# Attention with pooled queries, routed experts and a gated layer: tail sums in PSUM banks of their own, first copies in two portions, second expert's split ahead of seven gathers

**Profiler page.** One profiled execution on the slowest core, in us unless ns is written; L12 is line 12 of the kernel. 1 busy time (PEld: TensorE's weight loads), 2 busy tenths in 40 slices (PEclk: granted clock), 3 DMA queues, 4 the chain that ended last, 5 costly groups with the idle time before them and its releaser, 6 DMA issues. The chain is left out here.

```text
span 1448.6 us, 24529 instructions
## 1 busy us (share of the span) xinstructions
PE 1361.4 (94%) x7653; PEld 1200.4 (83%) x7653; DVE 850.3 (59%) x1622; ACT 620.5 (43%) x1523; POOL 383.8 (26%) x307
## 2 busy tenths in 40 slices
PE   3999999999999999749978999998999999999998
PEld 2788888888888888638867888878999999999997
DVE  2889999999999998554434444436532323332232
ACT  2878888888888887311243011005411111111111
POOL 2222222222222225566789013023101010200000
PEclk9999999999999999759989999999999999999999
DMA  7665555555656564257567222015300000000000
GB/s 167 144 155 126 126 126 126 126 126 127 133 130 133 132 133 128 82 162 226 182 205 236 68 66 73 22 44 174 117 30 15 30 15 31 15 22 1 0 23 22
DMA packets 125023, 144.91 MB, mean 100 GB/s; under 512 B 48352, under 2 KB 90848, under 8 KB 122912
## 3 DMA queue, kind: packets, MB, share of 16 engines
q1 hardware_dynamic: 109872, 103.37, 29.1%
q10 hardware_dynamic: 11648, 29.36, 6.4%
q0 software_dynamic: 3440, 11.27, 2.7%
HBM read 84.48 MB, written 19.66 MB: 72 GB/s over the span
## 5 line engine op out<-in xcount | busy, mean ns | idle before, releaser
L609 ACT ACTIVATE p_hl<-ps_t 128x512 fp32r<-128x512 f32 (+1 forms) x336 | 195.8, 585 | 80.3 <-PE ps_t L783 78.0
L733 DVE TENSOR_TENSOR p_hl<-ps_t,p_hl 128x512 fp32r<-128x512 f32 (+1 forms) x336 | 217.5, 667 | 14.8 <-ACT p_hl L609 9.2
L861 PE MATMUL ps_o<-p_hl,v_hl 128*128 128x512 f32 x576 | 204.8, 436 | 1.2 <-DVE kept_rows L683 1.2
L783 PE MATMUL ps_t<-ident,probs 128*128 128x128 f32 x1296 | 196.3, 273 | 0.7 <-DVE p_hl L733 0.4
L783 PEld LDWEIGHTS ps_t<-ident,probs 128*128 128x128 f32 x1296 | 159.9, 140 | 27.1 <-DVE kept_rows L653 2.8
L625 ACT ACTIVATE probs<-ps_s_late,neg_max 128x384 f32<-128x384 f32 x288 | 164.9, 577 | 30.7 <-DVE neg_max L676 29.2
L1670 ACT ACTIVATE silu<-ps_g 128x384 f32<-128x384 f32 x72 | 35.4, 492 | 315.4 <-PE ps_g L1776 315.4
L895 PE MATMUL ps_s_late<-kq_t 128*128 128x384 f32 x640 | 158.9, 359 | 8.3 <-ACT probs L625 6.6
L1723 DVE TENSOR_TENSOR silu<-ps_g,silu 128x384 f32<-128x384 f32 x72 | 40.1, 558 | 210.8 <-ACT silu L1670 210.8
L1103 POOL TENSOR_TENSOR w_parts<-raw_w,w_parts 128x1024 fp32r<-128x1024 f32 x56 | 132.1, 2402 | 91.3 <-ACT w_parts L1169 91.3
L1169 ACT ACTIVATE w_parts<-raw_w 128x1024 fp32r<-128x1024 f32 x56 | 58.5, 1058 | 212.5 <-POOL w_parts L1103 97.9
(11 more groups left out here) (196 smaller groups left out, 2847.6 us busy)
## 6 DMA issues: line engine op xcount, KB each, us to landing
raw_w<-in_moe_w ACTq DMA_DIRECT2D x56, 512.0 KB, 4.2
kq_t<-kept_rows SPq DMA_DIRECT2D x32, 608.0 KB, 6.3
kq_t<-kept_rows SPq DMA_DIRECT2D x32, 320.0 KB, 7.1
raw_k<-in_k SPq DMA_DIRECT2D x32, 288.0 KB, 5.6
raw_v<-in_v SPq DMA_DIRECT2D x16, 576.0 KB, 4.9
kq_t<-kept_rows SPq DMA_DIRECT2D x32, 288.0 KB, 7.1
raw_q<-in_q SPq DMA_DIRECT2D x32, 256.0 KB, 4.0
y_by_slot<-x_out SPq DMA_DIRECT2D x25, 256.0 KB
```

Of the source, the lines that this page charges most:

```text
L609: nc.scalar.activation(p_hi[prob_ring(kind, m)][:, 0:w], T[ring(kind, j)][:, 0:w], ACT.Copy).then_inc(hi_ready, 1)
L733: nc.vector.tensor_tensor(p_lo[n][:, 0:w], t[:, 0:w], p_hi[n][:, 0:w].bitcast(F32), ALU.subtract).then_inc(t_free, 1)
L783: last = nc.tensor.transpose(dst[:, n * P:(n + 1) * P], src, ident[:, :])
L861: last = nc.tensor.matmul(O[:, :], v_hl[v_par][:, c * P:(c + 1) * P], part[:, :], start=(i == 0 and n == 0), stop=(i == CH - 1 and n == 1))
```

**Timings so far.**

| | before |
|---|---|
| time, median of 3 (us) | 1451.9 (1449.99 to 1455.48) |
| profiled execution, its own time (us) | 1450.36 |
| its span (us) | 1448.6 |
| TensorE busy | 1361.4 us, 94% |
| VectorE / ScalarE / GpSimd busy | 59% / 43% / 26% |
| mean granted TensorE clock | 0.975 |
| granted clock, 600 to 640 us | 0.55 |
| granted clock, 640 to 660 us | 0.74 |
| granted clock, 740 to 750 us | 0.61 |
| longest single waits of TensorE behind the start | 7.83 us (at 746.5), 6.53 us (at 648.9) and 3.96 us (at 765.9), all ended by GpSimd's residues |
| DMA, mean over the span | 100 GB/s |

**Reference program.**

```python
# q, k, v: (4, 8, 1152, 64)
q_pool = q.reshape(B, H, S // 2, 2, D).mean(axis=3)
scores = (1 / sqrt(D)) * q_pool @ k.T
attn = softmax(scores, axis=-1)
x = (attn @ v) as rows (B * S/2, H * D)          # 2304 x 512

logits = x @ w_gate                              # 8 experts
e_idx = argmax(logits, axis=1); gate_w = softmax(logits)[e_idx]
eom = sigmoid(x @ w_output_gate)
for e in range(8):                               # w1: 512 x 1024, w2: 1024 x 512
    mask = e_idx == e
    out[mask] = gate_w * eom[:, e] * (relu(x[mask] @ w1[e]) @ w2[e])

g = out @ w_gate2                                # 512 x 1536
return (g * sigmoid(g) * (out @ w_val)) @ w_out
```

**Change tried.** Three separate things. In the tail the sums of unit "b" go to the bank `S[3]` and those of "c" to `S[0]`, the wait for the copies out of `O` is gone, both "x" steps come behind all products, and the normalisers are computed at step ("b", 4) instead of ("c", 0). At the start the K loads have a semaphore of their own, so that the first two groups are turned before the pooled Q is there, and the first pair's copies go as ten DMAs instead of six: four for the first eight chunks of K (rounded part and residue, both heads) once two groups are done, six for the rest. In the expert part GpSimd gathers two of the nine kept tiles, makes the second expert's eight residues, and gathers the other seven then; ScalarE makes that expert's first four rounded parts without waiting between them.

```diff
@@ -228,6 +228,7 @@
 
         zeros_ready = sem("zeros_ready")
         kq_loaded = sem("kq_loaded")
+        first_k_loaded = sem("first_k_loaded")
         v_loaded = sem("v_loaded")
         pool_chain = sem("pool_chain")
         consts_ready = sem("consts_ready")
@@ -257,8 +258,18 @@
         v_rows = v.rearrange("b h (p c) d -> (b h) p (c d)", p=P)
         q_rows = q.rearrange("b h (i r) d -> (b h) i (r d)", r=2)
         x_rows = x_dram.rearrange("(b i) (g c) -> b i g c", b=B, g=HP)
-        KQ_DMAS, X_DMAS, COPIES = 6, 3, 3
+        KQ_DMAS, X_DMAS, COPIES, FIRST_COPIES = 6, 3, 3, 5
         assert X_DMAS * PAIRS // 2 + 1 == X_STORES and x_out[0].shape[1] == TILES * ROW
+
+        def sums_of(kind, what):
+
+            if kind != "tail" or what == "a":
+                return O
+            return S[3] if what == "b" else S[0]
+
+        def copied(p):
+
+            return 16 * (COPIES * p + FIRST_COPIES)
 
         def bank(par, tile, b):
 
@@ -308,7 +319,7 @@
                     for h in range(2):
                         sp.dma_start(raw_k[:, :].rearrange("p (c h d) -> p c h d", h=2, d=D)[:, :, h, :],
                                      k_rows[bass.ds(2 * p + h, 1)].rearrange("h p (c d) -> (h p) c d", d=D)
-                                     ).then_inc(kq_loaded, 16)
+                                     ).then_inc(first_k_loaded if isinstance(p, int) and p == 0 else kq_loaded, 16)
                     qr = raw_q[:, :].rearrange("p (t c) -> p t c", t=TILES)
                     for h in range(2):
                         sp.dma_start(qr[:, QT * h:QT * h + QT, :],
@@ -365,8 +376,25 @@
                 load_kq(0)
                 load_v(0)
 
+                early = GROUP_CHUNKS[1][1] * P
+
+                def copy_first(h, rows, at, end, src_at):
+
+                    src = parts[h * D:h * D + D].bitcast(F32)
+                    sp.dma_start(kq_t[0][rows, h * HEAD + at:h * HEAD + end].bitcast(F32), src[:, src_at:src_at + end - at]
+                                 ).then_inc(kq_copied[h], 16)
+
+                upper, lower = slice(0, D), slice(D, P)
+                sp.wait_ge(t_free, 2)
+                for h in range(2):
+                    copy_first(h, upper, 0, early, 0)
+                    copy_first(h, lower, 0, early, LO_K)
+
                 sp.wait_ge(t_free, GROUPS)
-                copy_parts(0)
+                for h in range(2):
+                    copy_first(h, upper, early, HEAD, early)
+                    copy_first(h, lower, early, CH * P, LO_K + early)
+                    copy_first(h, lower, CH * P, HEAD, CH * P)
                 load_kq(1)
 
                 sp.wait_ge(v_split, 1)
@@ -403,7 +431,7 @@
                 store(LAST - 2, 1, "mid")
 
                 for h in range(2):
-                    sp.wait_ge(kq_copied[h], 16 * COPIES * PAIRS)
+                    sp.wait_ge(kq_copied[h], copied(LAST))
 
                 def load_down(j):
 
@@ -444,7 +472,7 @@
                 def q_sums(p):
 
                     rq = raw_q[:, :].rearrange("p (t r d) -> p t r d", t=TILES, r=2)
-                    pool.wait_ge(kq_loaded, 16 * KQ_DMAS * (p + 1))
+                    pool.wait_ge(kq_loaded, 16 * KQ_DMAS * (p + 1) - 32)
                     for h in range(2):
                         tiles = slice(h * QT, (h + 1) * QT)
                         last = nc.gpsimd.tensor_tensor(
@@ -598,7 +626,7 @@
                         if step[1] == 0:
 
                             for h in range(2):
-                                act.wait_ge(kq_copied[h], 16 * COPIES * (p + 1))
+                                act.wait_ge(kq_copied[h], copied(p))
                         group_hi(step[1], ring(kind, j))
                         return
                     m = sum(map(is_prob, steps(kind)[:j]))
@@ -683,13 +711,13 @@
                         nc.vector.tensor_copy(o_sb[:, 0:512], O[:, :]).then_inc(o_free, 1)
                     elif unit == "b":
                         dve.wait_ge(pv_done, upto(p, kind, is_prob, UNIT_LAST["b"]))
-                        nc.vector.tensor_copy(o_sb[:, 512:1024], O[:, :]).then_inc(o_free, 1)
+                        nc.vector.tensor_copy(o_sb[:, 512:1024], sums_of(kind, unit)[:, :]).then_inc(o_free, 1)
                     else:
 
                         dve.wait_ge(pv_done, upto(p, kind, is_prob, UNIT_LAST["c"]))
                         nc.vector.tensor_reduce(
                             o_rest[:, :].rearrange("p (a q) -> p a q", q=REM)[:, 0::3, :],
-                            O[:, 0:2 * P].rearrange("p (h s q) -> p h q s", h=2, s=2), AX, ALU.add).then_inc(o_free, 1)
+                            sums_of(kind, unit)[:, 0:2 * P].rearrange("p (h s q) -> p h q s", h=2, s=2), AX, ALU.add).then_inc(o_free, 1)
 
                 def normalisers(p, par):
 
@@ -710,7 +738,7 @@
 
                     t = T[ring(kind, j)]
                     what, i = step
-                    if step == ("c", 0):
+                    if step == (("b", 4) if kind == "tail" else ("c", 0)):
                         normalisers(p, par)
                     if what == "x":
                         c0, c1 = X_TILES[i]
@@ -750,7 +778,7 @@
                 def body(p, par, kind):
                     j = 0
                     for n, step in enumerate(UNITS):
-                        if step in steps(kind) and (kind, step) != ("tail", LAST_X):
+                        if step in steps(kind) and (kind, step[0]) != ("tail", "x"):
                             take(p, par, kind, j, step)
                             if lagged(kind, j) in UNIT_LAST.values():
                                 outputs(p, par, kind, lagged(kind, j)[0])
@@ -766,7 +794,8 @@
                         for n in range(j, j + LAG):
                             if lagged(kind, n) in UNIT_LAST.values():
                                 outputs(p, par, kind, lagged(kind, n)[0])
-                        take(p, par, kind, j, LAST_X)
+                        for i in range(2):
+                            take(p, par, kind, j + i, ("x", i))
                         last_logits(p, par)
 
                 for g in range(GROUPS):
@@ -827,7 +856,7 @@
                     else:
 
                         if i == 0:
-                            pe.wait_ge(kq_loaded, 16 * KQ_DMAS * (p + 2))
+                            pe.wait_ge(kq_loaded, 16 * KQ_DMAS * (p + 2) - 32)
                             pe.wait_ge(q_summed, 2 * (p + 2))
                         last = group(i, t)
                     last.then_inc(t_filled, 1)
@@ -849,16 +878,19 @@
                         pe.wait_ge(v_split, p + 1)
                         if kind != "first":
                             pe.wait_ge(o_free, 3 * p)
-                    if what == "b" and i == 0:
+                    if kind == "tail" and i == 0:
+
+                        pe.wait_ge(exp_done, 3 * TILES * p)
+                    elif what == "b" and i == 0:
                         pe.wait_ge(o_free, 3 * p - 2)
-                    if what == "c" and i == 0:
+                    elif what == "c" and i == 0:
                         pe.wait_ge(o_free, 3 * p - 1)
                     n = prob_ring(kind, m)
                     parts_of = (p_hi[n], p_lo[n])
                     if what in "ab":
                         c = (0 if what == "a" else CH) + i
                         for n, part in enumerate(parts_of):
-                            last = nc.tensor.matmul(O[:, :], v_hl[v_par][:, c * P:(c + 1) * P], part[:, :],
+                            last = nc.tensor.matmul(sums_of(kind, what)[:, :], v_hl[v_par][:, c * P:(c + 1) * P], part[:, :],
                                                     start=(i == 0 and n == 0), stop=(i == CH - 1 and n == 1))
                     else:
 
@@ -868,7 +900,7 @@
                             for h in range(2):
                                 c = h * CH + 3 * i + cc
                                 last = nc.tensor.matmul(
-                                    O[:, h * P:(h + 1) * P].rearrange("p (s q) -> p s q", s=2),
+                                    sums_of(kind, what)[:, h * P:(h + 1) * P].rearrange("p (s q) -> p s q", s=2),
                                     v_hl[v_par][:, c * P:(c + 1) * P], both[:, :, h], start=(i + cc + h == 0),
                                     stop=(i == 2 and cc == 2), skip_group_check=True)
                     last.then_inc(pv_done, 1)
@@ -888,7 +920,7 @@
                         pe.wait_ge(exp_done, 3 * (TILES * p + tile - 1) + b)
                     if tile in (0, QT) and b == 0:
 
-                        pe.wait_ge(kq_copied[tile // QT], 16 * COPIES * (p + 1))
+                        pe.wait_ge(kq_copied[tile // QT], copied(p))
                     ops = operands(par, tile)
                     for n, (w, head) in enumerate(ops):
                         at = head * HEAD + b * BLK
@@ -921,12 +953,15 @@
                         for n in range(j, j + LAG):
                             if is_prob(lagged(kind, n)):
```

(30 more changed lines are left out.)

**Predicted.** TensorE was taken to bound the kernel, with gains in three stretches where it waits: 3.7 + 2.9 + 7.9 = 14.5 us off 1451.9, about 1438 us, range 1432 to 1445.

**Outcome.** The edit hardly moved the run time (-0.33%).

| | before | after |
|---|---|---|
| time, median (us) | 1452.62 (1449.42 to 1455.48) | 1447.49 (1444.61 to 1449.88) |
| ratio | | 0.9967, 95% interval 0.9956 to 0.9978 |
| span of the profiled execution (us) | 1448.6 | 1444.7 |
| from the copy of the logits to the first matmul of the gated layer (us) | 612.16 to 983.17: 371.0 | 599.76 to 978.88: 379.1 |

The kernel is 5 us faster, a third of a per cent; 14.5 us were forecast. The last row of the table splits it: the expert part begins 12.4 us earlier and takes 8.1 us longer.

The account below looks back on a forecast made before the run.

Parts of the forecast that it names:

- The third term of the sum: Second expert: residues ahead of seven gathers release tile 1's up products 5.9 us earlier; faster clock 2 us more; 7.9 together.
- the strongest way to the other side: GpSimd's residues and VectorE's routing and splits slow each other; ten small copies cost SyncE more: 1454 us; slower 0.02.
- The start: Start of the kernel: early K copies leave near 9.5 us, first scores near 19.5 to 20 instead of 23.46; 3.7 us less.
- The tail: Tail: the 2.90 us wait for b's copy and most of 0.6 us go, normalisers cost perhaps 0.5; 2.9 us less.
- the later waits swallow little: Later TensorE waits of 7.83 and 3.96 us hang on its own down products, so move along and swallow little gain.

**Why the prediction was wrong.**

It forecast 1438 us with a range from 1432 to 1445; the kernel takes 1447.5. Two of the three gains came, one of them far larger than forecast; the third was a loss.

**Main cause: a VectorE operation kept out by GpSimd's residues.** The third term of the sum is the step that failed. The prediction reckoned that the second expert's residues, moved ahead of seven gathers, would start tile 1 by 5.9 us earlier and save 2 us of slow clock. It looked at what tile 1 needs, and not at what VectorE does in the time into which the residues moved. There stands its coefficient chain, ahead of tile 0's hidden rows. The first operation in it that reads two tiles from SBUF lasted 17.19 us instead of 0.35, until the last of eight residues had ended, and TensorE stood for 12.84 us. The expert part grew from 371.0 to 379.1 us. With this part of the change taken back, and the start and tail kept, the kernel took 1438.6 us; with the change whole and only the chain of eleven small operations moved out of the residues' way, 1436.2 us. The page "SBUF — State Buffer" of the Trainium skill, section "Who interferes with whom", says that a VectorE instruction with two SBUF inputs contends with a GpSimd instruction that reads SBUF, and that a reduction does not. By that rule the trace agrees: the reduction just before it took 0.29 us beside the same residues. The page lets the loser wait for the whole instruction of the other; here it waited for eight in a row. The prediction had named the two engines slowing each other, as the strongest way to the other side, but by turns and with no price from rows.

**The start** was forecast at 3.7 us. The first scores came 3.6 us earlier (19.87 against 23.46). That step was right. The last turn of probabilities came 4.9 us earlier; the 1.3 us more lie within the 4.5 us by which the end of attention varied between kernels with the same attention stage.

**The tail** was forecast at 2.9 us, by its waits alone. It brought 7.5 us, from 16.9 to 9.4 between the last turn of probabilities and the logits. The term was mis-sized because it left out the clock: 3.5 us were waits, the rest mainly slow matmuls. Before, the wait of 2.90 us was followed by the granted clock at 0.50 for the rest of the tail, so that unit "c"'s products took 4.08 us and eight turns 1.96; without the wait they take 2.12 and about 1. The tail's part of the change alone, put into the kernel before, took 1444.9 us, with the clock at 1.00 until its last turns. The same thought had been applied to the expert part and not to this one. The page "TensorE: Matmul & The Clock Gate" of the Trainium skill, section "Wait — 56ns, not 53.3ns?", gives 426.7 ns from one 512-column matmul to the next at 1.2 GHz and 215.7 at 2.4 GHz; the expert part's show 0.43 and 0.23 us.

**That the later waits swallow little** held for the waits that the prediction named (7.8 us the longest, before and after). It missed one that TensorE did not yet show. VectorE's second output copy waits until SyncE has stored tile 0's output; SyncE does that only behind the store of the seven late rows, and these come from GpSimd's late gathers, which start some 46 us behind the logits before and after the change. TensorE's third down products need VectorE's work behind that copy. Before, they started 1.1 us later than this chain allows, so an expert part started earlier could gain 1.1 us and no more. The kernel with the chain of small operations moved shows it: tile 2's turn began 9 us earlier than before (35.5 against 44.5 us behind the logits), and the gated layer 1.1 us earlier. So the forecast 7.9 us would not have come even without the long operation.

**A second stall** stands beside this. While GpSimd's seven kept and seven late gathers ran as one row of fourteen, TensorE's instructions started up to 2.8 us apart and VectorE started none for 7.8 us. In the changed kernel it costs 1.4 us. With the small operations moved it took 7.0 us, in which TensorE would have waited for the store anyway: where a pause took the stall away and made the store 4.6 us later, TensorE stood for 12.2 us in one wait. A pause between the two rows removed it in both kernels that had one; what the instructions wait for stays open. But the pause moved the late gathers back, and with them the store: 1444.9 us in all, and 1449.9 with a pause 3 us longer.

**In sum**, the expert part began 12.4 us earlier, 3.6 by the start and 7.5 by the tail (6.6 were forecast for both), the rest within the spread of the attention stage. 8.1 us were lost in the expert part: 5.8 until tile 2's turn, 1.4 in the second stall, and 0.9 behind it, where VectorE was late with the next rows. The range was too narrow at its upper end, as all three gains were added without a price on the one overlap that the change creates. The sum itself gives 1437.4, which the forecast rounds up.

**What to carry to other kernels.**

When work is moved on GpSimd, look at what VectorE does in its new time as well as at who waits for the work. A long unbroken run of GpSimd instructions that read SBUF can hold one VectorE operation with two SBUF inputs for all its length, so such operations belong outside it, or behind what others wait for. Before a stretch is made shorter, look also for chains that do not yet hold the busiest engine: here a store in SyncE's queue was 1.1 us short of being the limit, and that was all there was to gain in the expert part. And where a wait is taken away, look up the granted clock of what follows: the slow matmuls behind the wait can be worth more than the wait.

**What the runs showed of the hardware that was not expected.**

- A VectorE operation of 0.35 us waited through eight GpSimd operations of 2.3 us each without getting in between: 17.19 us. In the kernel before, a small VectorE operation in the tail (1.76 us) was held up by one GpSimd operation only and got in ahead of the next.
- During a row of fourteen indirect gathers at 1.25 us each, 10 us or more into the row, TensorE's instructions came up to 2.8 us apart (0.23 otherwise), and VectorE stood for 7.8 to 10.0 us; rows of eleven and of seven showed nothing like it on TensorE. The cause is not settled.
